# Attention, soft mixture of experts and a SoLU layer in one kernel: TensorE's front rounds as a loop with conditions, and the dispatch softmax kept slot by token

## The diff under test

TensorE's list of the front is now a set of helpers. Rounds 0 to 4 and 15 to 19 call them unrolled. Rounds 5 to 14 are a loop of five passes with two rounds each; parts that don't belong to every round, and the four places of x in its ring, stand under conditions on the loop's count. x is a ring of eight pairs of heads. The logits stay slot by token for the dispatch softmax: one maximum over the row, negated, and one exponential that also sums; both the exponentials and the logits are then turned to token by slot. The factors that join the four elements are put into the fold matrix, and TensorE adds the four elements' sums in PSUM. The front takes two rounds fewer.

```diff
-        ITER = G + 7
+        ITER = G + 5
# loads
-            sp.wait_ge(lt_mm, 2 * B)
+            sp.wait_ge(slot_mm, B)
             load_weight(sp, RS + 3)
# ScalarE, lag 4
+                    act.activation(edT[0:QR, :], psum[0:QR, 2, 0:TQ * P], ACT.Exp, bias=nmx[0:QR, b:b + 1],
+                                   accum_out=bs[0:QR, b:b + 1]).then_inc(d_exp, 1)
+                    wait(act, l_turned, b)
+                    act.activation(LT[0:QR, :], psum[0:QR, 2, 0:TQ * P], ACT.Copy).then_inc(lt_out, 1)
...
+                    act.activation(ed[:].rearrange("t i r -> t (i r)"), psum[:, 6, 0:TQ * QR], ACT.Copy).then_inc(d_out, 1)
# VectorE, lag 4 (before: colp, colr, bmax, diag, ed, esp in lags 4 to 7)
+                    dve.tensor_reduce(nmx[0:QR, b:b + 1], psum[0:QR, 2, 0:TQ * P], AX.X, ALU.max, negate=True)\
+                        .then_inc(lt_max, 1)
# VectorE, end: before, bw in five steps and four steps over acc (128 x 512)
+            dve.tensor_tensor(foldf[0:QR], fold[0:QR, 0:NS].unsqueeze(1).to_broadcast([QR, B, NS]),
+                              f[0:QR].unsqueeze(2).to_broadcast([QR, B, NS]), ALU.mult).then_inc(f_folded, 1)
...
+            dve.tensor_tensor(sT[:], psum[:, 0:DC, 0:NS],
+                              rinv[:].unsqueeze(1).to_broadcast([P, DC, NS]), ALU.mult).then_inc(slotT_out, 1)
# TensorE
-            for it in range(ITER):
...
+            def logits(done, p_left):
+
+                pe.wait_ge(xT_out, done * HP)
+                pe.wait_ge(p_out, p_left)
+                for c in range(DC):
+                    for n in range(NQ):
+                        last = pe.matmul(psum[n * NS:(n + 1) * NS, 2, 0:TQ * P], phis[:, c, :],
+                                         xT[:, c, n * TQ * P:(n + 1) * TQ * P], start=(c == 0), stop=(c == DC - 1),
+                                         skip_group_check=True)
+                last.then_inc(lt_mm, 1)
...
+            def turn_p(g, p, scores_next):
+
+                wait(pe, p_out, g)
+                pe.wait_ge(exped, g + 1)
+                for t in range(T):
+                    if t == T - 1 and scores_next:
+                        pe.wait_ge(kw_set, g * 2 + 6)
+                        pe.wait_ge(shifted, g + 2)
+                    last = pe.transpose(psum[:, 2 + t // 4, t % 4 * P:(t % 4 + 1) * P],
+                                        Z[:, p, t].rearrange("q h k -> q (h k)"), ident)
+                last.then_inc(p_turned, 1)
...
+            for it in range(5):
+                plain_round(it)
+            with pe.Fori(1, 6) as k:
+                for odd in range(2):
+                    it = k * 2 + (3 + odd)
+                    scores(1 - odd)
+                    with pe.If(k % 2 == 0):
+                        if odd == 0:
+                            logits(k // 2, it - 1)
+                        else:
+                            pe.wait_ge(d_out, k // 2)
+                            pe.wait_ge(l_out, k // 2)
+                    if odd == 0:
+                        with pe.If(k >= 3):
+                            pe.wait_ge(slot_out, (k - 1) // 2)
+                    pe.wait_ge(xT_out, it - 3)
+                    wait_pv(it - 2, 1 - odd, k * 16 + (16 + 16 * odd))
+                    for slot in range(HP):
+                        with pe.If(k % HP == slot):
+                            turn_x(2 * slot + odd)
+                    pv(1 - odd)
+                    if odd == 0:
+                        with pe.If(k % 2 == 0):
+                            turn_logits(k // 2, it - 2)
+                    else:
+                        for b in range(2):
+                            with pe.If(k == 2 * b + 2):
+                                slots_of(b * HP, it - 2)
+                    turn_p(it - 1, odd, True)
+            for it in range(15, G + 4):
+                plain_round(it)
...
+            for b in range(B):
+                if b < B - 1:
+                    pe.wait_ge(slot_out, b + 1)
+                for c in range(DC):
+                    if b == B - 1 and c % (DC // 2) == 0:
+                        pe.wait_ge((last_left, last_right)[c // (DC // 2)], 1)
+                    last = pe.matmul(psum[:, c, 0:NS], acc[0:QR, b, c * P:(c + 1) * P], foldf[0:QR, b, :],
+                                     start=(b == 0), stop=(b == B - 1), skip_group_check=True)
             last.then_inc(slotT_mm, 1)
```

More of the change, by code:

```diff
@@ L41, in program @@
     FC2 = F2 // P
-    TH = T // 2
+    NQ = 3
+    TQ = T // NQ
+    QR = NQ * NS
     TOK = B * S
@@ L69, in sem @@
             return ctx.enter_context(nc.semaphore(name))
-        (fixed, ones, cst, small, bmax, bsum, bw, acc, colp, colr, diag,
-         esp, nmax, rsum, negmax, esum, usum, negmean, ssq, scale, st, sT, L), RING = layout(top[0], [
-            ("fixed", [P, 3 * P + FC2], F32), ("ones", [P, P], F32), ("cst", [P, 4], F32),
+        (fixed, ones, cst, small, nmx, bs, nm12, negtop, f, fbs, tot, foldf, foldt, tsum, rinv, acc,
+         nmax, rsum, negmax, esum, usum, negmean, ssq, scale, st, sT, L), RING = layout(top[0], [
+            ("fixed", [P, 3 * P + FC2 + NQ], F32), ("ones", [P, P], F32), ("cst", [P, 4], F32),
             ("small", [P, 2 * NT], F32),
-            ("bmax", [P, B], F32), ("bsum", [P, B], F32), ("bw", [P, 4, B], F32), ("acc", [P, B, DM], F32),
-            ("colp", [P, NS], F32), ("colr", [P, 4, NS], F32), ("diag", [NS, NS], F32), ("esp", [P, NS], F32),
+            ("nmx", [P, B], F32), ("bs", [P, B], F32), ("nm12", [P, NQ, B], F32),
+            ("negtop", [P, 1], F32), ("f", [P, B], F32), ("fbs", [P, B], F32), ("tot", [P, 1], F32),
+            ("foldf", [P, B, NS], F32), ("foldt", [P, NS], F32), ("tsum", [P, NS], F32), ("rinv", [P, NS], F32),
+            ("acc", [P, B, DM], F32),
             ("nmax", [P, 2, T], F32), ("rsum", [P, 2, 2, T], F32), ("negmax", [P, 2, 1], F32),
@@ L349, in _ @@
                 if b is not None:
[L350 to L353, removed]
+                    act.wait_ge(lt_max, b + 1)
+                    wait(act, d_turned, b)
+                    act.activation(edT[0:QR, :], psum[0:QR, 2, 0:TQ * P], ACT.Exp, bias=nmx[0:QR, b:b + 1],
+                                   accum_out=bs[0:QR, b:b + 1]).then_inc(d_exp, 1)
+                    wait(act, l_turned, b)
+                    act.activation(LT[0:QR, :], psum[0:QR, 2, 0:TQ * P], ACT.Copy).then_inc(lt_out, 1)
                 if 0 <= it - 3 < G:
@@ L357, in _ @@
                     if g % HP == 0:
-                        wait(act, lt_mm, 2 * (g // HP))
+                        wait(act, lt_mm, g // HP)
                     act.activation(xT[:, g % HP, :], psum[:, 6:8, :].rearrange("d a c -> d (a c)")[:, 0:T * P],
@@ L365, in _ @@
                 if b is not None:
[L366 to L369, removed]
-                if b is not None:
[L371 to L379, removed]
+                    act.wait_ge(d_turned, b + 1)
+                    wait(act, slot_mm, b)
+                    act.activation(ed[:].rearrange("t i r -> t (i r)"), psum[:, 6, 0:TQ * QR], ACT.Copy).then_inc(d_out, 1)
+                    act.wait_ge(l_turned, b + 1)
+                    act.activation(L[:, b * T:(b + 1) * T, :].rearrange("t (q i) s -> t i q s", q=NQ),
+                                   psum[:, 7, 0:TQ * QR].rearrange("t (i q s) -> t i q s", i=TQ, q=NQ),
+                                   ACT.Copy).then_inc(l_out, 1)
+                    if b == B - 1:
+                        act.wait_ge(top_ready, 1)
+                        act.activation(f[0:QR, :], nmx[0:QR, :], ACT.Exp, scale=-1.0, bias=negtop[0:QR, :])\
+                            .then_inc(f_ready, 1)
+                b = batch_at(it, 5)
+                if b is not None:
+                    act.wait_ge(slot_mm, b + 1)
                     if b < B - 1:
-                        act.wait_ge(slot_mm, b + 1)
-                        act.activation(acc[:, b, :], psum[:, 6, :], ACT.Copy).then_inc(slot_out, 1)
+                        act.activation(acc[0:QR, b, :], psum[0:QR, 6, :], ACT.Copy).then_inc(slot_out, 1)
+                    else:
+                        act.activation(acc[0:QR, b, 0:DM // 2], psum[0:QR, 5, 0:DM // 2], ACT.Copy)\
+                            .then_inc(last_left, 1)
             act.wait_ge(c_shift, 1)
@@ L458, in _ @@
                         .then_inc(shifted, 1)
[L459 removed]
+                b = batch_at(it, 4)
                 if b is not None:
[L461 to L463 removed]
+                    dve.wait_ge(lt_mm, b + 1)
+                    dve.tensor_reduce(nmx[0:QR, b:b + 1], psum[0:QR, 2, 0:TQ * P], AX.X, ALU.max, negate=True)\
+                        .then_inc(lt_max, 1)
                 if 0 <= it - 2 < G:
@@ L480, in _ @@
[L480 to L503, removed]
@@ L514, in _ @@
[L514 to L528, removed]
+            dve.wait_ge(lt_max, B)
@@ new lines, in _ @@
```

(193 more changed lines are left out.)

66 lines of the change are left out of this document (34 added, 32 removed).

## What the kernel has to compute

```python
# 1. attention: B=4, H=8, S=768, D=64; chunks of 32 queries, each against
#    8 memory keys and a window of 16 + 32 + 8 keys
for c in range(nc):
    scores = scale * np.matmul(q_c, k_full.transpose(0, 1, 3, 2))
    scores = scores - np.max(scores, axis=-1, keepdims=True)
    a = np.exp(scores)
    a = a / (np.sum(a, axis=-1, keepdims=True) + 1e-09)
    out[:, :, c_start:c_end] = np.matmul(a, v_full)
x = out.transpose(0, 2, 1, 3).reshape(B * S, H * D)      # 3072 x 512
# 2. soft mixture of experts: 8 experts with 4 slots each
logits = x @ phi                                         # 3072 x 32
d = np.exp(logits - logits.max(0, keepdims=True))        # dispatch: over tokens
d /= d.sum(0, keepdims=True) + 1e-09
slot_input = (d.T @ x).reshape(E, 4, D)                  # 32 x 512
for e in range(E):
    slot_out[e] = np.maximum(slot_input[e] @ w1[e], 0.0) @ w2[e]
c = np.exp(logits - logits.max(1, keepdims=True))        # combine: over slots
c /= c.sum(1, keepdims=True) + 1e-09
x = c @ slot_out.reshape(32, D)
# 3. second layer, on 3072 tokens: h = x @ w_in, u = h * softmax(h),
#    layer norm of u with gain g_ln, then @ w_out
```

## The kernel as it stood

| | |
|---|---|
| median of three runs | 398.35 us (397.25 to 399.2) |
| profiled execution | 401.4 us, its span 399.6 us |
| TensorE busy | 325.2 us, 81% |
| VectorE, ScalarE, GpSimd busy | 187.2, 161.0, 92.7 us |
| DMA moved | 70.42 MB, mean 176 GB/s |
| instruction queue | 31 packets, 0.51 MB |
| attention rounds and their drain | 0 to about 166 us |
| experts | about 166 to 215 us |
| last stage | about 215 to 399.6 us |

### Profiler output for the unedited kernel

How to read it: one execution, slowest core, us unless ns; L and a number is a source line. 1 busy time by engine, 2 the same in 40 slices (tenths; PEclk the granted TensorE clock), 3 DMA queues, 4 the chain that set the end, 5 groups by cost and what they waited for, 6 DMA issues and landing times.

```text
span 399.6 us, 11079 instructions
## 1 busy us (share of the span) xinstructions
PE 325.2 (81%) x4616; PEld 234.2 (59%) x4616; DVE 187.2 (47%) x310; ACT 161.0 (40%) x268; POOL 92.7 (23%) x220
## 2 busy tenths in 40 slices
PE   1585667667868756899985289999999999999996
PEld 1464546535744622233321178888888888888885
DVE  1443344624453322840003367576766667575740
ACT  1232224313333412011305456565656564646551
POOL 3223111130210000000002863233232324242410
PEclk9998689988797966799998569999999999999999
DMA  8987797876795779189994000101010101001011
GB/s 323 352 313 253 290 374 252 302 281 212 244 366 190 277 280 354 67 312 394 376 397 207 0 0 26 55 26 52 26 52 26 52 26 52 26 39 40 26 52 52
DMA packets 14628, 70.42 MB, mean 176 GB/s; under 512 B 1536, under 2 KB 1664, under 8 KB 12928
## 3 DMA queue, kind: packets, MB, share of 16 engines
q1 hardware_dynamic: 14592, 69.87, 46.5%
HBM read 63.57 MB, written 6.29 MB: 175 GB/s over the span
## 4 chain that ended last, share of the span: by engine, by line
PE 58%; issue 33%; DMA 3%; POOL 3%; DVE 2%; ACT 1%; SPq 0%; POOLq 0%
PE psum L808 33%; PE psum L822 5%; PE psum L626 4%; PE psum L667 4%; DMA qk<-in_qk_dram 3%; PE psum L715 3%; PE psum L795 3%; PE psum L654 2%; POOL wraw L296 1%; PE psum L677 1%; POOL kW L285 1%; PE psum L637 1%; PE psum L703 1%; ACT e_sb L422 1%; DVE negmax L594 1%
## 5 line engine op out<-in xcount | busy, mean ns | idle before, releaser
L808 PE MATMUL psum<-Wh,utH 128*128 128x512 f32 x192 | 77.6, 404 | 0.8 <-DVE utL L585 0.8
L808 PE MATMUL psum<-Wh,utL 128*128 128x512 f32 x192 | 75.5, 393 | 0.0
L808 PE MATMUL psum<-Wl,utH 128*128 128x512 f32 x192 | 75.4, 393 | 0.0
L585 DVE TENSOR_TENSOR utL<-psum,utH 128x512 fp32r<-128x512 f32 x48 | 33.1, 691 | 56.0 <-ACT utH L431 56.0
L626 PE MATMUL psum<-kW,qk 64*32 64x64 f32 x1536 | 24.2, 264 | 23.6 <-issue 13.2
L667 PE MATMUL psum<-vW,PT 64*32 64x65 f32 x1536 | 24.2, 250 | 22.4 <-issue 22.2
L285 POOL COPY kW<-qk 128x1344 f32<-128x1344 f32 x16 | 20.9, 1307 | 92.6 <-DMA qk<-in_qk_dram 92.6
L422 ACT ACTIVATE e_sb<-psum,negmax 128x1024 f32<-128x1024 f32 x24 | 26.8, 1116 | 38.5 <-DVE negmax L594 38.5
L808 PEld LDWEIGHTS psum<-Wh,utH 128*128 128x128 f32 x192 | 36.6, 190 | 8.3 <-DVE utL L585 1.5
L808 PEld LDWEIGHTS psum<-Wl,utH 128*128 128x128 f32 x192 | 36.5, 190 | 7.7
L808 PEld LDWEIGHTS psum<-Wh,utL 128*128 128x128 f32 x192 | 36.6, 190 | 6.8
(11 more groups left out here) (111 smaller groups left out, 460.2 us busy)
## 6 DMA issues: line engine op xcount, KB each, us to landing
qk<-in_qk_dram SPq DMA_DIRECT2D x16, 784.0 KB, 6.3
vW<-in_v_dram SPq DMA_DIRECT2D x16, 780.0 KB, 5.9
ring<-in_w_dram SPq DMA_DIRECT2D x24, 512.0 KB, 6.5
slot<-in_w_dram SPq DMA_DIRECT2D x6, 2048.0 KB, 9.6
ring<-in_w_dram SPq DMA_DIRECT2D x3, 2048.0 KB, 11.2
out_dram<-o_sb SPq DMA_DIRECT2D x24, 256.0 KB, 2.0
slot<-in_w_dram SPq DMA_DIRECT2D x2, 1024.0 KB, 8.5
w_in_sb<-in_w_in_dram SPq DMA_DIRECT2D x2, 1024.0 KB, 13.2
```

The source lines that it names most:

```text
L585: dve.tensor_tensor(utL[:, pp, cs, :].rearrange("p c t -> p (c t)"), psum[:, 4 + half, :], utH[:, pp, cs, :].bitcast(F32).rearrange("p c t ...
L808: last = pe.matmul(psum[:, 6 + p, :], a[:, p, c, :], w[:, c, :], start=(c == 0 and a is utH and w is Wh), stop=(c == FC2 - 1 and w is Wl))
```

## Measured

Faster: a run takes 4.6% less time than it did.

The changed kernel takes 379.52 us (378.03 to 382.38) against 398.77 us for the kernel before, measured beside it. The ratio is 0.9541, with a 95% interval of 0.9484 to 0.9598: 4.6% faster, some 18 us (four runs of each). The profiled execution has a span of 379.1 us, against 399.6. The page's line on the instruction queue q8 (packets, MB, share) is the first thing to look at; before, it was 31 packets and 0.51 MB. (A second queue of that kind, q14, moved 5 packets of 0.04 MB in all in both kernels.)

The account below looks back on a forecast made before the run. The prediction took TensorE's waits for its own instructions, beside DMA, to limit the attention rounds, with DMA bounding them once the waits go. Sum: 398.35 - 12 (rounds) - 9 (tail) + 1.5 (weight load) = 378.9 us; predicted 379, range 367 to 395.

Parts of the forecast that it names:

- The bound on the rounds: In rounds 5 to 14, once the waits go, DMA bounds a round: about 2.33 MB at some 360 GB/s, 6.5 us.
- The rounds: Ten attention rounds as five passes over one loaded body: at most 16 us gained, 12 taken for branches and body size.
- 24.8 us of waits: TensorE between 44 and 126 us: 13 waits ending on issue, read as waits for its own instructions.
- The tail: From the start of the last x write to the end of the sT copy: 23.2 us becomes about 14.4, 9 less.
- The late weight load: One 2 MB weight load waits for the last slot matmuls and lands in the load-filled expert stage: plus 1.5 us.
- The way to the other side: Loop body too large to stay loaded, each jump back waits 3.7 us: 409 us; slower by over 0.5% had chance 0.11.

## Review

### Why the prediction was right

The forecast was 379 us with a range of 367 to 395; the kernel takes 379.5. The direction and the main cause were right. The bound on the rounds was not, and the sizes of the terms were off both ways (3.9 us too little gained in the rounds, 4.7 too much around the tail), so that the sum hits to a us is luck.

**Main cause.** TensorE stopped for its own instructions while its list was unrolled, and a body of two rounds that stays loaded ends that. Between 52.95 and 126.3 us the kernel before loaded 15 packets of instructions and waited 21.8 us on issue; the changed kernel loaded none in the same eight rounds, which took 49.7 us instead of 73.35. With the loop undone and all else kept, the time is that of the kernel before (ratio 1.0023, interval 0.9968 to 1.0077). With a body of four rounds, which was loaded anew in its second pass (9 packets), it is 0.8% slower than before.

The Trainium skill, "Runtime: NRT & Kernel Launch", section "Instruction fetch mechanics", says that instructions come in blocks of 16 KiB. This case agrees: 31 packets carried 0.51 MB, 16.5 KB each. The same section of the Trainium skill warns that a taken branch to a block outside a window of two such blocks stops the engine, and that kernels prefer full unrolling. By that rule each of the four jumps back would have loaded again; here a body of 992 matmuls and weight loads, for which the first pass loaded 4 packets, was repeated four times without one packet, so the measurement decides against a window that small. The 3.34 us at the jump back of the four-round body is what the rule describes, once the body is too long.

**The rounds, forecast 12 us less, measured 15.9.** The term was built as 24.8 us of waits held down by a floor of 6.5 us a round. That floor was the failed step: "DMA then bounds a round: about 2.33 MB at some 360 GB/s". The loads then ran at 367 GB/s, with a DMA share of 0.97, so it looks like a bound; but with the loads of the experts' first weights moved out of the rounds, a third less data, a round still took 6.1 us instead of 6.2. What bounds it is TensorE's own list: 5.1 us busy and 1.0 us of waits where its conditions stand. The first pass, which has to load the body, lost 7.7 us: 21.2 us for two rounds, where the kernel before took 13.5. The eight later rounds gained 23.7 us: waits on issue fell by 13.6 us and busy time by 10.8, and the forecast had nothing for the second. With the stops gone the clock was granted at 0.97 on average instead of 0.86; the loop alone, with the old softmax and the same number of records, brings 8.4 of the 10.8 us, and the shorter list the rest.

Two readings of the forecast were off here. It took the stretch from 44 to 126 us for ten rounds, 8.2 us each; rounds 5 to 14 run from 39.5 to 126.3 us, 8.7 each, and with that its own floor would have allowed 22 us and not 16. And the DMA shares of 0.73 to 0.89 that it gives up to 142 us hold from 40 to 120 us; from 120 to 140 us the share is 0.65, at 235 GB/s.

**The tail, forecast 9 us less, measured 7.7, less 3.4 given back just before it.** The forecast took the path from the last write of x to `sT`, which holds the slots' inputs for the experts, by itself. On that path the slot matmuls took 1.9 us instead of 3.6, but copy, fold and scale together 5.4 instead of 1.5, because the four elements are now folded by 32 records (4.84 us) instead of 8 (1.08 us), and the logits 3.4 instead of 2.7: they ran at a granted clock of 0.56, and with the loop undone the same 24 records ran at 1.00 and took 1.9 us. What was left out is the drain, from the scores of round 15 to the last write of x: 16.0 us before, 19.3 after. The third element's slot matmuls did not vanish from the tail; they moved in front of the last write of x, into rounds that still load their instructions. That shows with the loop undone, where the drain takes 22.8 us and these matmuls meet a wait of 3.46 us. It isn't the whole of it: with the loop alone and the slot matmuls left in the tail the drain takes 18.7. How the 3.4 us divide is open. Drain and tail together are 39.1 us before and 34.8 after, 4.3 less. Without the loop they are 2.8 less, and the whole kernel shows no gain.

**The late weight load, forecast 1.5 us more.** From `sT` to the first matmul of the last stage it is 57.8 us before and 59.1 after, 1.3 more. With the loop alone, where this load stands at its old place, it is 60.3, and the last stage, with the same code, differs by 1.5 us between executions. So no run shows that the load costs anything.

**The way to the other side.** The forecast priced a body too long to stay loaded at 409 us, with every jump back waiting 3.7 us. It didn't happen with two rounds. It is a real way: with four rounds the one jump back waited 3.34 us, and the kernel took 401.9 us against 397.9 beside it.

**Adding the two halves.** The sum treated the loop and the rework as independent. Alone they give 4 to 7 us (four runs, no interval) and nothing; together they give some 18. In rounds 5 to 14 it is 9.4 us for the loop, 0.9 lost for the rework, and 15.9 for both. The rework shortens TensorE's list and its conditions, and here that only counted once the list, and not its loading, was the limit.

### What to carry to other kernels

When an engine idles in waits that end on nothing and the instruction queue moves packets at those times, the engine is waiting for its own code; count the packets by stretch before and after a change, for they tell at once whether a loop's body stays loaded. Make the body short enough for that before anything else, since the body that was too long here lost all of the gain and paid for the jump as well. The first pass, which loads the body, lost 7.7 us here, so a loop has to have enough passes behind it. Test a presumed DMA bound by taking loads away. Work taken off such an engine's list was worth nothing here until the loading was gone, so judge the two changes together.

### What the runs showed of the hardware

- TensorE repeated a body of 992 matmuls and weight loads (and its branches, waits and register steps) four times with no packet on q8; a body of 1,784 was loaded anew, 9 packets from the end of its first pass to that of its second. Where the limit lies between them was not tried.
- A packet of instructions cost TensorE 1.69 us of waiting on average at a DMA share of 0.78 and 0.96 us at 0.63, for the same 17 packets in the same rounds (one trace each).
- Conditions on the loop's count don't look free on TensorE: where they stand before the transposes of x it waited 0.66 to 1.95 us in six of eight rounds, by the same amounts to 0.05 us at a DMA share of 0.97 and of 0.72, and about 1 us a round in all.
- Stops for instructions came with a lower clock: the granted share was 0.84 to 0.86 in the unrolled rounds 7 to 14 and 0.97 to 0.98 in the looped ones, where TensorE had nine waits on issue of at most 2.0 us instead of twelve of up to 3.7.
- High DMA share is no proof of a DMA bound: at 0.97 and 367 GB/s a looped round took 6.2 us; at 0.72 and 243 GB/s it took 6.1.
